# A wider clip of the decays, merged scatters and another order of the start-up in a mixer and MLP kernel

### Which function is being tuned?

```python
def _attn_ref(q, k, v, a_re, a_im):               # (4, 8, 768, 48) each
    mag = np.sqrt(a_re * a_re + a_im * a_im)      # a_re in 0.85 .. 0.95, a_im = 0.1 * randn
    scale = np.minimum(mag, 0.999) / (mag + 1e-06)
    a_re_n, a_im_n = (a_re * scale, a_im * scale)
    for t in range(S):
        ar, ai = (a_re_n[:, :, t, :, None], a_im_n[:, :, t, :, None])
        new_re = ar * S_re - ai * S_im
        new_im = ar * S_im + ai * S_re
        kv = np.einsum('bhd,bhe->bhde', k[:, :, t], v[:, :, t])
        S_re, S_im = (new_re + kv, new_im)
        y[:, :, t] = np.einsum('bhd,bhde->bhe', q[:, :, t], S_re)
    return y

def _moe_ref(x, w_in, w_out):                     # x (3072, 384), d_ff 2048
    h = x @ w_in
    return (h * np.clip(h + 3.0, 0.0, 6.0) / 6.0) @ w_out

def _moe2_ref(x, w1, w2, w3, w_out):              # d_ff 1024
    return ((x @ w1) * (x @ w2) @ w3) @ w_out
```

### Which lines change?

The pair scatter copies chunks 0 and 1 of a unit with one DMA instead of two for each of its ten parts; for unit 0 ScalarE issues half of them. `F` is now indexed by the chunk in its unit. In the start-up, the steps of unit 1, the weight splits and the w3 products stand in other slots, four weight pieces are loaded at once, and the order of SyncE's issues at a chunk's end is another. The logarithm of the decay is clipped elementwise at -0.625 in an operation of its own, and the flag comes from the least of all its elements instead of that of the chunk sums.

```diff
-MIN_CHUNK_LOGR = -40.0
+MIN_LOGR = -0.625
...
...
@@ -290,7 +290,7 @@
         PADS = 12
 
         ORDER_W = (0, 1, 4, 2, 5, 3, 6, 7)
-        SPLIT_W = {(-1, 7): (0,), (-1, 8): (1,), (-1, 9): (4,), (0, 1): (2,), (0, 3): (5,), (0, 5): (3,), (0, 7): (6,), (0, 9): (7,)}
+        SPLIT_W = {(-1, 0): (0,), (-1, 5): (1,), (-1, 9): (4,), (0, 1): (2,), (0, 3): (5,), (0, 5): (3,), (0, 7): (6,), (0, 9): (7,)}
 
         def w_ready(i):
 
@@ -299,17 +299,17 @@
         def steps(u, sl):
 
             if u == -2:
-                return [(0, sl)] + [(1, 0)] * (sl == 15)
+                return [(0, sl)]
             if u == -1:
-                return [(1, t) for t in {0: (1, 2, 3), 1: (4,), 2: (5,), 3: (6,), 4: (7,), 5: (8,), 6: (9,), 8: (10,), 9: (11,)}.get(sl, ())]
+                return [(1, t) for t in {0: (0, 1, 2, 3), 1: (4,), 2: (5,), 3: (6,), 4: (7,), 5: (8,), 6: (9,), 7: (10,), 8: (11,)}.get(sl, ())]
             if u == 0:
                 return {15: [(2, 12), (2, 13)], 0: [(1, 12)], 1: [(1, 13)]}.get(sl, [(2, sl - 3)] if sl >= 3 else [])
             return [(u + 2, sl)] if u + 2 < NU and sl < 14 else []
 
         W4 = x2_sb
 
-        W3_MM = {-2: {5: 40, 12: 2}, -1: {0: 7, 1: 7, 2: 4, 3: 4}}
-        W3_COPY = {(-2, 12): (0, 1, 2, 3, 4), (-1, 1): (5,), (-1, 2): (6,), (-1, 3): (7,)}
+        W3_MM = {-2: {5: 44}, -1: {0: 8, 1: 2, 2: 2, 3: 1, 4: 2, 5: 2, 6: 1, 7: 2}}
+        W3_COPY = {(-2, 15): (0, 1, 2, 3, 4), (-1, 2): (5,), (-1, 5): (6,), (-1, 8): (7,)}
         assert sum(sum(n.values()) for n in W3_MM.values()) == FT2 * FT2
         w3_banks = acc + hb
 
@@ -332,16 +332,22 @@
                     (f[r:r + P - D2, 6:8, :], b[D2:P, 0:2, :]),
                     (f[r + P - D2:r + D, 6, :], b[D2:D2 + 16, 2, :]), (f[r + P - D2:r + D, 7, :], b[D2 + 16:P, 2, :]))
 
-        def scatter_pair(eng, p, c, i):
+        def scatter_pair(eng, p, i):
 
             eng.wait_ge(s[("pair_cos", "pair_sin")[i]], 2 * (p + 1))
-            g = CPU * p + c
-            if g >= 2:
-                eng.wait_ge(s["y_summed"], g - 1)
+            if p > 0:
+                eng.wait_ge(s["y_summed"], CPU * p)
             else:
                 eng.wait_ge(s["pads_cleared"], PADS)
-            for dst, part in scattered(qk(f_of(g)), qk((QKc, QKs)[i])[:, c * KT:(c + 1) * KT, :], (0, YM)[i]):
-                eng.dma_start(dst, part).then_inc(s[f"f_dma{c}"], 16)
+            r = (0, YM)[i]
+            f = F2[:, :].rearrange("p (c n) -> p c n", c=2)
+            b = (QKc, QKs)[i][:, 0:2 * KT * QK].rearrange("p (c n) -> p c n", c=2)
+            done = s["f_pair_dma"]
+            eng.dma_start(f[r:r + D, :, 0:3 * QK], b[0:D, :, :]).then_inc(done, 16)
+            eng.dma_start(f[r:r + D, :, 3 * QK:6 * QK], b[D:D2, :, :]).then_inc(done, 16)
+            eng.dma_start(f[r:r + P - D2, :, 6 * QK:8 * QK], b[D2:P, :, 0:2 * QK]).then_inc(done, 16)
+            eng.dma_start(f[r + P - D2:r + D, :, 6 * QK:7 * QK], b[D2:D2 + 16, :, 2 * QK:3 * QK]).then_inc(done, 16)
+            eng.dma_start(f[r + P - D2:r + D, :, 7 * QK:8 * QK], b[D2 + 16:P, :, 2 * QK:3 * QK]).then_inc(done, 16)
 
         def last_of_batch(g):
             return g % CPB == CPB - 1
@@ -352,11 +358,11 @@
 
         def f_of(g):
 
-            return F[g % 2]
+            return F[g % CPU % 2]
 
         def wait_f(eng, g):
 
-            eng.wait_ge(s[f"f_dma{g % CPU}"], 16 * FD * (g // CPU + 1))
+            eng.wait_ge(s["f_pair_dma" if g % CPU < 2 else "f_last_dma"], 16 * FD * (g // CPU + 1))
 
         def w3_products(u, sl):
 
-MIN_CHUNK_LOGR = -40.0
+MIN_LOGR = -0.625
...
@@ -666,9 +671,9 @@
                 sp.wait_ge(s["last_sin"], 2 * (p + 1))
                 sp.wait_ge(s["y_summed"], CPU * p + 1)
                 for src, r in ((QKc, 0), (QKs, YM)):
-                    f, b = qk(f_of(CPU * p + 2)), qk(src)[:, 2 * KT:3 * KT, :]
+                    f, b = qk(F[0]), qk(src)[:, 2 * KT:3 * KT, :]
                     for dst, part in scattered(f, b, r):
-                        sp.dma_start(dst, part).then_inc(s["f_dma2"], 16)
+                        sp.dma_start(dst, part).then_inc(s["f_last_dma"], 16)
 
             def load_w(i):
                 if i >= PIECES // 2:
@@ -725,21 +730,20 @@
                     load_last(0)
             for i in range(2):
                 load_v(i)
-            for i in range(2):
+            for i in range(PIECES // 2):
                 load_w(i)
             for u in units:
                 for sl in range(FT1):
-                    if (u, sl) == (-1, 5):
-                        for i in range(len(w3_banks), FT2):
-                            store_w3(i)
+                    for i in w3_ready(u, sl):
+                        store_w3(i)
                     if (g := chunk(u, sl, "YU")) is not None:
-                        store_x(g)
                         if g % CPU == 0:
                             scatter_last(g // CPU)
                         if g + 2 < NC:
                             load_v(g + 2)
-                        if g == 1:
+                        if g == 2:
                             load_w(4)
+                        store_x(g)
                         if g == 2:
                             for i in range(5, PIECES):
                                 load_w(i)
@@ -752,14 +756,9 @@
                         if t == 11 and p + 1 < NU:
                             load_a(p + 1)
                         if t == 13:
-                            for c in range(2):
-                                for i in range(2):
-                                    scatter_pair(sp, p, c, i)
-                            if p == 0:
-                                for i in range(len(w3_banks)):
-                                    store_w3(i)
-                                for i in (2, 3):
-                                    load_w(i)
+                            scatter_pair(sp, p, 0)
+                            if p > 0:
+                                scatter_pair(sp, p, 1)
                     if sl == 2 and u >= 1:
                         store_x2(sp, u - 1)
                     if u == NU - 1 and sl == 8:
@@ -1075,6 +1074,8 @@
                     if n is None:
                         for p, t in steps(u, sl):
                             pre(p, t)
+                            if (p, t) == (0, 13):
+                                scatter_pair(act, 0, 1)
                     for i in w3_ready(u, sl):
                         act.wait_ge(s["w3_row_summed"], i + 1)
                         if i >= W3_SLOTS:
@@ -1131,7 +1132,9 @@
                     dve.tensor_scalar(W1[:, :], W1[:, :], 0.5, LN_CAP, ALU.mult, ALU.min).then_inc(s["ln_mag_capped"], 1)
                     dve.wait_ge(s["ln_one_more"], p + 1)
                     dve.wait_ge(s["ln_mag_capped"], p + 1)
-                    dve.tensor_tensor(AR[:, :], W1[:, :], W4[:, :], ALU.subtract).then_inc(s["log_r"], 1)
+                    dve.tensor_tensor(W1[:, :], W1[:, :], W4[:, :], ALU.subtract).then_inc(s["log_r"], 1)
+                    dve.wait_ge(s["log_r"], p + 1)
+                    dve.tensor_reduce(least[:, p:p + 1], W1[:, :], AXIS.X, ALU.min).then_inc(s["least_log_r"], 1)
                 if t == 5:
                     dve.wait_ge(s["atan_recip"], 2 * p + 2)
                     dve.wait_ge(s["half_turn"], p + 1)
@@ -1140,7 +1143,9 @@
                     dve.scalar_tensor_tensor(out=W2[:, :], in0=W3[:, :], scalar=QUARTER_TURN, in1=W2[:, :],
                                              op0=ALU.subtract, op1=ALU.mult).then_inc(s["atan_arg"], 1)
                 if t == 6:
-                    dve.wait_ge(s["log_r"], p + 1)
+                    dve.tensor_scalar(AR[:, :], W1[:, :], MIN_LOGR, None, ALU.max).then_inc(s["log_r_clipped"], 1)
+                    dve.wait_ge(s["log_r_clipped"], p + 1)
+                    dve.wait_ge(s["least_log_r"], p + 1)
                     if p == 0:
                         dve.wait_ge(s["pads_cleared"], PADS)
                     for j in range(KT):
@@ -1162,7 +1167,6 @@
                     dve.tensor_scalar(W2[:, :], W4[:, :], float(1 / np.pi), ROUND, ALU.mult, ALU.add).then_inc(s["turns_rounded"], 1)
                     dve.wait_ge(s["turns_rounded"], 2 * p + 1)
                     dve.tensor_scalar(W2[:, :], W2[:, :], ROUND, None, ALU.subtract).then_inc(s["turns_rounded"], 1)
-                    dve.tensor_reduce(least[:, p:p + 1], blocks(W1)[:, :, P - 1], AXIS.X, ALU.min).then_inc(s["least_log_r"], 1)
                 if t == 9:
                     dve.wait_ge(s["turns_rounded"], 2 * p + 2)
                     dve.scalar_tensor_tensor(out=W3[:, :], in0=W4[:, :], scalar=float(1 / np.pi), in1=W2[:, :],
@@ -1177,8 +1181,8 @@
                     if p == 0:
                         dve.wait_ge(s["pads_cleared"], PADS)
                     else:
-                        for c in range(CPU):
-                            dve.wait_ge(s[f"f_dma{c}"], 16 * FD * p)
```

(13 more changed lines are left out.)

### Where does the old version spend its time?

The page is one execution under the profiler, slowest core; times in us unless marked ns, Lnnn a source line. Parts: engine busy times, 40 slices in busy tenths (PEclk is TensorE's granted clock), DMA queues, the critical chain, the costliest instruction groups (busy, mean ns, idle before and its releaser), DMA issues.

```text
span 939.9 us, 14826 instructions
## 1 busy us (share of the span) xinstructions
PE 879.1 (94%) x5721; PEld 806.7 (86%) x5721; DVE 497.0 (53%) x797; ACT 430.7 (46%) x653; POOL 71.6 (8%) x64
## 2 busy tenths in 40 slices
PE   6976977799999999998999999999999999999996
PEld 3655877698998989998989999998888888888885
DVE  5797578688688687697687443742121111111111
ACT  5755565666656646745755323742122222222211
POOL 1000000000000000000000000002221131312121
PEclk9997999999999999999999999999999999999998
DMA  9678331633433333334342325201020202010001
GB/s 350 200 232 268 53 94 43 169 94 94 119 95 104 109 94 110 103 109 119 84 114 61 95 59 186 92 18 42 1 68 1 68 1 68 1 37 31 4 30 36
DMA packets 65753, 85.86 MB, mean 91 GB/s; under 512 B 8208, under 2 KB 51856, under 8 KB 65680
## 3 DMA queue, kind: packets, MB, share of 16 engines
q1 hardware_dynamic: 65680, 84.87, 30.2%
HBM read 45.22 MB, written 11.01 MB: 60 GB/s over the span
## 4 chain that ended last, share of the span: by engine, by line
PE 56%; DVE 14%; ACT 13%; issue 10%; SPq 4%; DMA 2%; DVEq 0%; ACTq 0%
PE hb L950 11%; PE hb L809 8%; PE acc L829 8%; PE acc L972 8%; PE bQ L950 5%; PE bR L950 5%; PE acc L903 3%; DVE g_sb L1265 3%; PE bP L972 3%; DVE gL L1218 2%; DVE x_sb L1155 2%; ACT t_sb L1054 2%; SPq L344 1%; ACT gH L1044 1%; PE hb L903 1%
## 5 line engine op out<-in xcount | busy, mean ns | idle before, releaser
L809 PE MATMUL hb<-xHL,winH 128*128 128x384 f32 x768 | 163.2, 347 | 9.7 <-DMA xHL<-yHL 9.6
L829 PE MATMUL acc<-gH,woutH 128*128 128x384 f32 x384 | 129.8, 338 | 17.7 <-DVE gL L1218 10.7
L1044 ACT CAST gH<-g_sb 128x384 fp32r<-128x384 f32 x128 | 65.8, 514 | 172.6 <-DVE g_sb L1265 172.6
L809 PEld LDWEIGHTS hb<-xHL,winH 128*128 128x128 f32 x768 | 134.2, 192 | 12.4 <-DMA xHL<-yHL 10.4
L1356 POOL TENSOR_TENSOR pL<-p_sb,pH 128x512 fp32r<-128x512 f32 x48 | 67.0, 1395 | 856.4 <-ACT pH L1105 856.4
L829 PE MATMUL acc<-gH,woutL 128*128 128x384 f32 x384 | 128.9, 336 | 0.0
L829 PE MATMUL acc<-gL,woutH 128*128 128x384 f32 x384 | 128.6, 335 | 0.0
L1265 DVE SCALAR_TENSOR_TENSOR g_sb<-t_sb,hb 128x384 f32<-128x384 f32 x128 | 70.9, 554 | 94.4 <-ACT t_sb L1054 88.2
L1054 ACT ACTIVATE t_sb<-hb,cst 128x384 f32<-128x384 f32 x128 | 74.1, 579 | 59.7 <-PE hb L809 59.5
L829 PEld LDWEIGHTS acc<-gH,woutH 128*128 128x128 f32 x384 | 72.3, 188 | 22.2 <-issue 19.1
L809 PE MATMUL hb<-xHL,winL 128*128 128x384 f32 x384 | 88.3, 338 | 0.0
(11 more groups left out here) (152 smaller groups left out, 1588.9 us busy)
## 6 DMA issues: line engine op xcount, KB each, us to landing
F<-QKc SPq DMA_DIRECT2D x48, 146.2 KB, 3.1
F<-QKs SPq DMA_DIRECT2D x48, 146.2 KB, 3.1
xHL<-yHL SPq DMA_DIRECT2D x48, 144.0 KB, 2.7
QKs<-in_qk_x_dram SPq DMA_DIRECT2D x8, 768.0 KB, 5.5
AR<-in_a_re_x_dram SPq DMA_DIRECT2D x8, 576.0 KB, 3.9
AI<-in_a_im_x_dram SPq DMA_DIRECT2D x8, 576.0 KB, 5.4
v_sb<-in_v_dram SPq DMA_DIRECT2D x24, 192.0 KB, 2.6
x_dram<-x_sb SPq DMA_DIRECT2D x24, 192.0 KB, 2.1
```

The costliest lines, as they stand in the source:

```text
L809: mm = pe.matmul(o, w[:, kk * DF1 + ft * P:kk * DF1 + (ft + 1) * P], xv(u)[:, 2 * kk + part, :], start=(i == 0), stop=(i == 8))
L829: mm = pe.matmul(acc[m][:, 0:UNIT], w[:, ft * DM + m * P:ft * DM + (m + 1) * P], gg[:, (n % 3) * UNIT:(n % 3 + 1) * UNIT], start=(ft == 0 ...
L1044: act.copy(gH[:, (n % 3) * UNIT:(n % 3 + 1) * UNIT], g_sb[:, :]).then_inc(s["hswish_high"], 1)
```

### How fast was the old version?

| | |
|---|---|
| median of three runs | 941.65 us (940.62 to 945.27) |
| the profiled execution | 941.65 us, span 939.9 us |
| TensorE (PE) busy | 879.1 us (94%) |
| VectorE (DVE) busy | 497.0 us (53%) |
| ScalarE (ACT) busy | 430.7 us (46%) |
| TensorE busy in 60 to 80 us | 10.21 us of 20 |
| TensorE busy in 80 to 200 us | 97.2 us of 120 |
| TensorE busy in 200 to 300, 300 to 400, 400 to 500, 500 to 600 us | 98.06, 95.98, 95.71, 100.00 us |
| `hb` product (L809) waiting for the DMA xHL<-yHL, 36 to 100 us | 6.0 us |
| `bQ` product (L859) waiting for the DMA F<-QKs, 36 to 100 us | 0.5 us |

### What was expected?

The prediction took the in-order start-up relay before unit 0's first product as the bound, with matmuls filling the span from 200 us. It summed 941.6 + 8 + 1 + 1 to about 951 us, range 943 to 958.

### Faster or slower?

Slower: a run takes 3.2% more time than it did.

The changed kernel took 972.65 us (median of four runs, 970.61 to 974.85) beside 941.17 us for the kernel before in the same comparison: the ratio is 1.0325, with a 95% interval of 1.0283 to 1.0367. It is slower, as forecast, but by 31 us instead of 10, and outside the stated range. The profiled execution took 974.57 us, near the upper end of these, so the profile shows a loss of some 33 us.

The account below looks back on a forecast made before the run.

Parts of the forecast that it names:

- the start-up's relay: Run-up to unit 0's first product: engines working strictly in order pass work on; only there, or by making VectorE late, can the change matter.
- chunk 0 is held by what stands ahead of its mask: On VectorE, the mask at 47.6 us stands behind unit 1's squares; the scatter held chunk 0's scores at most 0.5 us.
- chunk 0's output moves from 50.9 to 59 us: Start-up: later squares and the split of piece 0 (1.5 us ScalarE, 1.75 us VectorE) come before chunk 0's mask.
- The squares of unit 1: On VectorE: begin near 44 us, 5 us later, after ScalarE's five scatter issues and five row copies end near 43.
- five scatter issues take 3.4 us on ScalarE: Start-up: five issues cost about 3.4 us; two runs of five go, the rest is shared by SyncE and ScalarE.
- the last store of x moves by 7 to 11 us: SyncE, start-up: the last store, issued until 80.6 us before, moves 7 to 11 us, and unit 0's first product with it.
- the merged scatter only removes issues: Pair scatter: half of its issues are removed; no cost for the merge enters the sum.
- the clip and the wide minimum cost about 2 us: VectorE: about 2 us added per unit; 1 us of that on unit 0's chain, most later falling into idle time.
- the later units lose nothing but the clip's 1 to 3 us: From 200 us on matmuls fill the span; the clip's later VectorE work costs 1 to 3 us in all.

### Why was the prediction right in direction and wrong in size?

The prediction said slower, 951 us, and the measured time was 972.65. Two causes overlap, the new order of the start-up and the merged scatter, and either without the other costs about two thirds of the 31 us.

By where the time is lost the main cause is the new order: 26.7 of the 33 us that the profiled execution lost lie in the start-up, where the first hidden block of the first MLP came at 112.8 us instead of 86.1. With the merged scatter taken out of the changed kernel it still came at 109.7, against 88.4 with the clip alone, and the time was 962.5 us against 942.2; nothing was lost behind that block. The clip, put in alone, costs 3.4 us of these 20.

The second is the merge: chunk 0 of each unit now waits for chunk 1's copies too. Put alone into the kernel before it cost 21.5 us (963.8), and with the order of the start-up put back the changed kernel still took 965.0. The common wait is what costs: with the twenty small copies kept and chunk 0 made to wait for both chunks' copies, the kernel before took 974.9 us.

Which of the two weighs more in the end is not decided: the changed kernel gained 8 us in the median (12 in the profiled execution) when the new order was taken out, and 10 (10.5) when the merge was. They do not add because the merge's wait of 5 to 7 us at chunk 0 is hidden when the new order makes chunk 0 late anyway, and because its waits in the later units sum to 7.6 us in the changed kernel and 14.4 in the kernel with the merge alone.

- **That the start-up's relay decides, and that chunk 0 is held by what stands ahead of its mask: right.** With four w3 products and one split of a weight piece moved behind chunk 0's transposition and mask, chunk 0's output came at 58.3 us instead of 65.7, the first hidden block 10.2 us and the end 4.9 us earlier.
- **That chunk 0's output moves from 50.9 to 59 us: too small, it came at 65.7.** The step that failed took the row copies for a cost of ScalarE only. Four of the products that the change puts ahead of chunk 0's transposition write a bank whose row must have been copied first; that copy stood behind the scatter issues on ScalarE. TensorE stood still for 8.3 us. The squares of unit 1, which stand ahead of the mask, were forecast to begin near 44 us and began at 50.6.
- **That five scatter issues take 3.4 us on ScalarE as they do on SyncE: too small.** That was the figure of the small copies, and of these five took 3.3 us on ScalarE too. Of the merged ones five took 4.1 to 4.4 us in the start-up on SyncE alone, and 6.0 on ScalarE and 6.8 on SyncE when both issued at once. The Trainium skill ("DMA: Bandwidth & Descriptors", section "Issuing engines are not separate DMA queues") says that copies started by several engines end up on the same 16 DMA engines and interleave, so that a second issuing engine saves only its issue time. The trace agrees: the DMA engines were busy 99 to 109% by the profile from 36 to 48 us, and the ten merged issues ended 7.7 us after the first began, where SyncE alone needed 8.6.
- **That the last store of x moves by 7 to 11 us, hardly more than chunk 0's output: too small.** Its last issue moved from 80.0 to 103.1 us, and the first product of the MLP from 81.9 to 108.9, by 27 us, 12 of them behind chunk 0's output. The store of chunk 0 stands behind the ten last-chunk copies and holds chunk 1 (3.8 us beyond chunk 0's 14.8), chunk 2's output loses 1.4 us more, the w3 row store and two loads ahead of the last store take 3.5 us, and 3.5 us more pass from its first issue to the first product. That last part goes with the weight piece issued just ahead: with the piece behind the store its copies landed in 1.8 to 2.6 us instead of 4.0 to 5.5. But then ScalarE waited for the piece, the first hidden block came only 0.8 us earlier, and the later units lost more: 973.05 us against 967.7.
- **That the merged scatter only removes issues, entered in the sum as nothing: wrong.** Alone it cost 21.5 us, and on top of the rest of the change 10.2. In the kernel with the merge alone chunk 0's scores started at 49.2 us instead of 43.3, and TensorE waited 19.3 us in eight places for F. The reason is the wait, not the size of the copies: with the small copies and the common wait the scores also started at 49.2 us.
- **That the clip and the wide minimum cost about 2 us: a little small.** Put into the kernel before alone they cost 3.4 us (945.7 against 942.3).
- **That the later units lose nothing but the clip's 1 to 3 us: right about the new order, wrong about the merge.** Between the first and the last hidden block the changed kernel took 6.3 us more than the kernel before; with the merge taken out, 1.3 us less. TensorE's busy share of 96 to 100% in these units had been read as proof that the scatter could not matter there; yet chunk 0's scores stand in TensorE's own order, and whatever they wait for stops the other products behind them.

Left open: how the 12 us behind chunk 0's output divide when each link is mended alone, and how much the early load of two weight pieces adds. That the merge costs 10 us in the changed kernel and 21.5 alone is measured. SyncE's order of the v load explains a part at most: by comparison of traces it shifts four of the later scatters by 0.6 us each. No run changed that order alone.

### What carries over to other kernels?

When transfers are merged, ask what waits for the first part of the merged data: the price is set by the earliest consumer, and it is paid even where the engine is busy 95% of the time, as TensorE was from 200 to 600 us in the kernel with the merge alone. When work is moved between slots of engines that run in order, follow each moved instruction's own waits (which bank must be free, which copy frees it, and what stands ahead of that copy on its engine), and not only its duration. And edits in such a relay neither add nor undo one by one: 20 and 21.5 us gave 31 together, and when the last store was put ahead of a weight load, the wait for the store shrank by 5.7 us and the wait for the weights took its place.

### What did the runs show of the hardware?

TensorE's granted clock fell while it waited for the row copy, and the work behind the wait ran at about half speed. The stretches of the changed kernel (bounds and length in us, busy time of TensorE, its weight loads, VectorE, ScalarE and GpSimd, granted clock, share and GB/s of the DMA engines):

```profile
36.00:38.00 2.00, 0.30 (x1) 0.00 (x0) 2.00 (x4) 0.67 (x1) 0.00 (x0) 1.00 1.01 412
38.00:40.00 2.00, 0.00 (x0) 0.00 (x0) 1.85 (x4) 0.00 (x0) 0.00 (x0) 0.78 1.03 268
40.00:42.00 2.00, 0.00 (x0) 0.00 (x0) 0.00 (x0) 0.00 (x0) 0.00 (x0) 0.50 1.09 158
...
46.00:48.00 2.00, 2.00 (x5) 1.07 (x4) 0.00 (x0) 0.06 (x1) 0.00 (x0) 0.50 1.09 257
48.00:50.00 2.00, 2.00 (x8) 1.21 (x7) 0.00 (x0) 0.00 (x0) 0.00 (x0) 0.66 0.83 304
50.00:52.00 2.00, 2.00 (x10) 1.34 (x9) 0.69 (x3) 1.86 (x5) 0.00 (x0) 1.00 0.04 15
```

The granted clock went from 1.00 (2.4 GHz) to 0.50 (1.2 GHz) after the products stopped at 36.3 us, and was back at 1.00 from 50 us. The eight matmul instructions in between took 5.20 us, while sixteen right behind them took 5.33. So the wait of 8.3 us cost some 2.5 us more than its own length.

The same stretches show the DMA engines as full at 158 GB/s as at 412: with the scattered copies among the transfers, their busy share says little of the bytes moved.

The cost of issuing a copy was not fixed. In the start-up five small scatter copies took 3.1 to 3.9 us to issue, on SyncE alone or with ScalarE issuing too; five merged ones, of twice the bytes, took 4.1 to 4.4 us on SyncE alone and 6.0 and 6.8 us with both engines issuing. Full DMA engines do not explain it by themselves: with the small copies they were busy 99 to 110% from 36 to 44 us as well.
